# Attention and two MLPs on one core: values before transposes in each slot of the attention stage

**Profile.** The page is one execution under the profiler, slowest core; times in us unless marked ns, Lnnn a source line. Parts: engine busy times, 40 slices in busy tenths (PEclk is TensorE's granted clock), DMA queues, the critical chain, the costliest instruction groups (busy, mean ns, idle before and its releaser), DMA issues.

```text
span 674.7 us, 11153 instructions
## 1 busy us (share of the span) xinstructions
PE 667.6 (99%) x4168; PEld 657.3 (97%) x4168; DVE 433.3 (64%) x591; ACT 416.8 (62%) x747; POOL 434.0 (64%) x440
## 2 busy tenths in 40 slices
PE   8999999999999999999999999999999999999998
PEld 7999999999999999999999999999999999999998
DVE  5889999899999856413797156215992464137961
ACT  5788898888888966545455366345444465355441
POOL 6868686675868437665665766666666666666653
PEclk9999999999999999999999999999999999999999
DMA  6775456564544234343443553444444544435432
GB/s 148 177 170 126 106 124 154 140 162 110 123 115 123 74 104 133 117 134 95 156 125 97 153 172 128 131 131 114 135 126 127 171 127 125 125 110 140 125 109 79
DMA packets 43349, 86.75 MB, mean 129 GB/s; under 512 B 6688, under 2 KB 9312, under 8 KB 43296
## 3 DMA queue, kind: packets, MB, share of 16 engines
q1 hardware_dynamic: 40768, 83.32, 45.8%
q10 hardware_dynamic: 2528, 2.72, 1.2%
HBM read 74.78 MB, written 2.40 MB: 114 GB/s over the span
## 4 chain that ended last, share of the span: by engine, by line
PE 94%; POOL 2%; ACT 2%; DMA 1%; DVE 1%; SPq 0%; issue 0%; POOLq 0%
PE ps L840 21%; PE ps L842 21%; PE ps L841 21%; PE ps L803 11%; PE ps L790 10%; PE ps L780 5%; PE ps L781 4%; DMA q_raw<-in_qT 1%; ACT prob L467 1%; ACT big_hi L463 1%; PE ps L774 1%; PE ps L776 1%; PE ps L775 1%; POOL w_lo L369 0%; DVE big_lo L626 0%; DVE prob L745 0%
## 5 line engine op out<-in xcount | busy, mean ns | idle before, releaser
L432 POOL TENSOR_TENSOR w_lo<-k_raw,w_hi 128x512 fp32r<-128x512 f32 x204 | 267.8, 1321 | 160.6 <-ACT w_hi L457 160.5
L457 ACT CAST w_hi<-k_raw 128x512 fp32r<-128x512 f32 x204 | 125.2, 619 | 135.2 <-PE ps L842 123.4
L840 PE MATMUL ps<-xt_hi,w_hi 128*128 128x384 f32 x480 | 161.3, 336 | 0.0
L841 PE MATMUL ps<-xt_lo,w_hi 128*128 128x384 f32 x480 | 160.4, 334 | 0.0
L842 PE MATMUL ps<-xt_hi,w_lo 128*128 128x384 f32 x480 | 160.3, 334 | 0.0
L840 PE MATMUL ps<-big_hi,w_hi 128*128 128x384 f32 x336 | 113.3, 337 | 0.0
L842 PE MATMUL ps<-big_hi,w_lo 128*128 128x384 f32 x336 | 113.0, 336 | 0.0
L841 PE MATMUL ps<-big_lo,w_hi 128*128 128x384 f32 x336 | 113.0, 336 | 0.0
L619 DVE TENSOR_SCALAR_CACHE_REDUCE prob<-ps 128x1152 f32<-128x1152 f32 x72 | 97.6, 1356 | 21.7 <-PE ps L781 10.8
L463 ACT CAST big_hi<-ps 128x512 fp32r<-128x512 f32 (+1 forms) x144 | 89.0, 641 | 33.4 <-PE ps L790 32.4
L626 DVE TENSOR_TENSOR big_lo<-ps,big_hi 128x512 fp32r<-128x512 f32 (+1 forms) x144 | 102.2, 750 | 1.8 <-ACT big_hi L463 0.8
(11 more groups left out here) (73 smaller groups left out, 928.5 us busy)
## 6 DMA issues: line engine op xcount, KB each, us to landing
k_raw<-in_w_stream SPq DMA_DIRECT2D x204, 256.0 KB, 2.6
q_raw<-in_qT SPq DMA_DIRECT2D x30, 288.0 KB, 4.8
v_raw<-in_v SPq DMA_DIRECT2D x16, 288.0 KB, 5.1
k_raw<-in_kT SPq DMA_DIRECT2D x15, 288.0 KB, 4.4
kt<-w_hi SPq DMA_DIRECT2D x15, 288.0 KB, 3.2
kt<-w_lo SPq DMA_DIRECT2D x15, 288.0 KB, 5.2
out_x<-prob ACTq DMA_DIRECT2D x12, 192.0 KB, 3.6
inv_wide<-inv_rows SPq DMA_DIRECT2D x8, 144.0 KB, 4.2
```

The lines of the kernel that those rows point to most:

```text
L432: g.tensor_tensor(w_lo[:, s, :], w_raw[:, s, :], w_hi[:, s, :].bitcast(F32), ALU.subtract).then_inc(w_ready.sem, 1)
L457: a.copy(w_hi[:, s, :], w_raw[:, s, :]).then_inc(whi_ok.sem, 1)
L840: mm(dst, wh, hi_of(k), start=first and n == 0, stop=False)
L841: mm(dst, wh, lo_of(k), start=False, stop=False)
```

**Old kernel.**

| | before |
|---|---|
| time, median of 3 runs | 676.6 us (676.49 to 677.65) |
| time of the profiled execution | 676.47 us |
| its span in the trace | 674.7 us |
| TensorE matmul (PE) busy | 667.6 us (99%) |
| TensorE weight load (PEld) busy | 657.3 us (97%) |
| VectorE (DVE) busy | 433.3 us (64%) |
| ScalarE (ACT) busy | 416.8 us (62%) |
| GpSimd (POOL) busy | 434.0 us (64%) |
| granted TensorE clock, mean | 1.0 |

**Computes.**

```python
batch, n_heads, seq, head_dim = (2, 8, 1152, 64)
q_pool = q.reshape(B, H, S // factor, factor, D).mean(axis=3)      # factor = 2
scores = scale * np.matmul(q_pool, k.transpose(0, 1, 3, 2))
scores = scores - np.max(scores, axis=-1, keepdims=True)
attn = np.exp(scores)
attn = attn / (np.sum(attn, axis=-1, keepdims=True) + 1e-09)
return np.matmul(attn, v).astype(np.float32)
```

**Change tried.** TensorE's order in a slot becomes scores, values, transposes. The wait for `t_free` moves out of `transposes` (in the loop over slots) to the front of the values: a piece of values is cut at the border of the two groups, and each part waits for its group's low part. A piece that lies in the second group alone waits for both. What was not waited for there is waited for in front of the transposes.

```diff
@@ -781,11 +781,12 @@
                         done = mm(dst[:, gi], qt_lo[:, par, cols], kt[:, par, keys], start=False, stop=True)
                 done.then_inc(s_full.sem, 1)
 
-            def transposes(k, freed=None):
+            def transposes(k, freed=None, apart=False):
 
                 pe.wait_ge(p_exp.sem, p_exp.more())
                 for gi, (j0, j1) in enumerate(GROUPS):
-                    pe.wait_ge(t_free.sem, t_free.more())
+                    if not apart:
+                        pe.wait_ge(t_free.sem, t_free.more())
                     for j in range(j0, j1):
                         done = nc.tensor.transpose(ps_t[gi][:, (j - j0) * P:(j - j0 + 1) * P],
                                                    p_tile(k)[:, j * P:(j + 1) * P], ident[:, :])
@@ -817,13 +818,22 @@
                         pe.wait_ge(const_in.sem, const_in.more(16))
                         pe.wait_ge(s_free.sem, s_free.more())
                         pe.sem_inc(t_free.sem, len(GROUPS))
-                    if k >= 2 or not first:
-                        transposes((k - 2) % NK, kq_free if k in (SHARED, NK - 1) else None)
+
+                    waited = 0
                     for par, part, j0, j1 in SLOT_V[k]:
                         if par == 0 or not first:
                             if j0 == 0 and (par == 1 or not first):
                                 pe.wait_ge(fold_ok.sem, fold_ok.more())
-                            values(par, part, j0, j1)
+                            for g0, g1 in GROUPS:
+                                if j0 < g1 and j1 > g0:
+                                    groups = GROUPS.index((g0, g1)) + 1
+                                    pe.wait_ge(t_free.sem, t_free.more(groups - waited))
+                                    waited = groups
+                                    values(par, part, max(j0, g0), min(j1, g1))
+                    if k >= 2 or not first:
+                        if waited < len(GROUPS):
+                            pe.wait_ge(t_free.sem, t_free.more(len(GROUPS) - waited))
+                        transposes((k - 2) % NK, kq_free if k in (SHARED, NK - 1) else None, apart=True)
 
             pe.wait_ge(const_pe.sem, const_pe.more())
             keep_warm(WARM_UP)
```

**Predicted.** TensorE was taken to bound the attention; 4.0 us per head pair plus restarts made 4.8 us, over seven full pairs and the first one's half about 36 us on 676.5 us. Forecast 711 us, range 697 to 724.

**Effect.** New time over old: 1.044, so slower.

The kernel became slower: 706.65 us (706.51 to 707.11, 4 runs) against 676.86 us (676.49 to 677.65, 4 runs), a ratio of 1.044 with a 95% interval of 1.0428 to 1.0453, or 29.8 us.

A forecast was written before the change was run, and what follows sets the result against it.

The forecast's parts named there:

- the mechanism: Attention: values now wait for low parts with only 1.95 us of work between; halves ready about 1.96 and 2.7 us after transposes start.
- the largest term of the sum: Attention slots whose values need both halves of the low parts at once: about 0.8 us lost in each.
- Slots 6, 8, 1 and 3: Attention slots whose values need both halves of the low parts at once: about 0.8 us of wait each.
- Slots 7, 0, 2: Attention slots whose values begin with the first half of the low parts: about 0.1 us lost each.
- slot 4: Attention slot with longer scores, whose values begin with the first half: nothing lost.
- slot 5: Attention slot whose values need the second half one block later: 0.5 us lost.
- the restarts: TensorE after a wait in the attention: weight load no longer hides, an estimated 0.1 us for each of eight.
- The first pair's half: The half of the first head pair that has values, counted with seven full pairs in the sum of about 36 us.
- That the loss would reach the end: Behind the attention TensorE has no slack, so it hands the loss of about 36 us on to the end.

**Why the prediction was right.**

The forecast was 711 us, in a range of 697 to 724, from a sum of about 36 us; measured were 706.65 us, slower by 29.8 us. The direction, the mechanism and the largest term of the sum were right. (The sum gives 676.5 + 36 = 712.5 us; why the forecast stands 1.5 us lower is not said.)

In what follows a slot is the turn of one tile of queries, nine to a pair of heads: the tile's scores, the transposes of an older tile, and a piece of the values. The transposes of a slot come in two halves of four and five blocks; each half is cast by ScalarE, and VectorE's subtraction then leaves its low part.

**The main cause.** With values ahead of the transposes, the wait for the low parts of the last transposes stands in front of the values, where only transposes (0.90 us) and scores (1.05 us) lie between. The low parts take longer than those 1.95 us: the first half is ready after about 2.0 us, the second after 2.74 us. TensorE, which was almost packed in the attention, stands still in every slot whose values begin in the second half, for 0.76 us in the one that was measured by its starts. The waits of TensorE for a low part in front of the values went from none on its row to 38, 20.0 us by the trace. With the waits alone put back in front of the transposes in the five slots per pair that go on with an older product, and the new order kept, the kernel took 681.75 us instead of 706.65: about 25 of the 29.8 us came back, and the ratio to the kernel before fell from 1.044 to 1.0054. With the opposite, both halves waited for in every slot, it took 727.93 us.

**Slots 6, 8, 1 and 3**, whose values begin in the second half, predicted at 0.8 us of wait and 0.1 us for the restart, lost 0.78 to 0.86 us each, 3.34 us of the 3.82 us per pair. This term was right. **Slots 7, 0, 2**, which begin with the first half, were predicted at 0.2 us each (0.1 for the wait, though its own working gives 1.96 - 1.95 = 0.01, and 0.1 for the restart) and lost 0.09, 0.06 and 0.13; **slot 4**, predicted at nothing, lost 0.08.

**The mis-sized term is slot 5**: 0.5 us and a restart were predicted, 0.12 us measured. The wait in its values is there, and its values took 0.47 us longer than before (mean of seven pairs). But the kernel before already stood for about 0.4 us in that slot, at the transposes: in one such slot their weight loads waited 0.26 and 0.25 us. With the change, by the starts of the products, the transposes took 0.26 us less and the scores, up to the next kind of work, 0.09 us less, which leaves 0.12. The prediction took from TensorE's row of waits (0.3 us for a low part in the whole run) that there were none; the row of weight loads has 2.2 us of them. The 0.48 us between forecast and measurement in each of seven pairs is 3.4 us of the 6 us between the sum and the measured loss.

The second, smaller size is the restarts, 0.1 us for each of eight. In the changed kernel the first product of values behind a wait is followed by the next after 0.25 us (165.22 to 165.47) and not 0.15, but before, behind the transposes, it was 0.23 us already (157.54 to 157.77, also 320 columns). What is new is that the scores, now behind the transposes, pay such a slow start: 0.26 us (163.33 to 163.59) where two of them otherwise start 0.17 to 0.18 us apart. So some 0.1 us per slot is real, from another place than the one named.

In all, the seven full pairs lost 26.7 us where the sum has 33.6. The first pair's half was put at 2.4 us, and the second pair starts 2.8 us later; the end of the attention, which the sum leaves out, added 1.1 us. That these two errors run against the first, and brought the sum nearer to the measured loss, is luck.

The Trainium skill, "TensorE: Matmul & The Clock Gate", "Step-by-step: what each phase is for", says that TensorE can pull weight loads ahead of matmuls still in flight. The trace of the changed kernel agrees inside a run of products: at 163.94 us the weight load of a score is recorded with the start of the product ahead of it, 0.17 us ahead of its own. Behind a wait the load and its product are recorded with the same start, 165.22 us where that slot's values begin, so nothing was pulled ahead there.

**What the order alone costs** was not in the sum as such: with the waits in front of the values only where the values need them, the ratio to the kernel before is 1.0054 (1.0035 to 1.0074), 681.75 us against 677.81 us. In the two profiled executions the MLP's first product starts 5.4 us later (245.81 instead of 240.43). The seven pairs make 3.1 us of it, 0.44 us each, of which slot 1 has 0.26, where the next scores wait for the row maximum. Another 1.6 us are lost before the second pair and 0.7 us at the end of the attention; these were not taken apart, and their cause stays open.

**That the loss would reach the end** was right: from the MLP's first product to the end it is 434.2 us before and 434.0 us after, so nothing behind the attention gave any of it back.

**What to carry to other kernels.**

When a consumer is moved ahead of a producer in a loop, ask for each piece what it reads, and wait for that alone. A semaphore that counts "the last one is done" also makes pieces wait that read only older data, and here this was most of the loss. To price the move, compare the chain from the producer's start (transpose, cast, subtraction: 2.74 us) with the work that is left between (1.95 us). And read the waits of the engine in the old kernel from its weight loads and from the starts of its matmuls, not from the matmuls' row of waits alone, slot by slot: a slot that already waits loses less.

**What the runs showed of the hardware.**

With gaps of about 0.75 us in four of nine slots, and transposes in 0.90 us of each, the granted clock of the changed kernel stayed at 1.00 (its level of 2.4 GHz) from 40 to 360 us, a stretch that holds the attention from its second pair on, to its end at about 271 us.

The recorded ends of matmuls hide short waits: the wait counted on TensorE is 0.60 us where the starts show a gap of 0.76 us. For the length of such a gap the starts of the instructions are the better measure.
